# Attention, expert routing and a two-layer network in one kernel: first pair, last unit and first two expert slots rearranged

## The diff under test

- Opening: the first unit's scores are made product by product (high parts first) and begin when the high parts are split. Fillers go from 8 to 6 and from 8 to 5. VectorE scales the embedding rows between the first maxima and the first masks, and forms its constants in unit 3 and no longer in unit 1. Pair 1's last group is split by ScalarE ahead of unit 0's copies. The embedding's load is issued after the first queries.
- Last pair: some score banks are reassigned. The last unit turns its last keys and makes its PV in a bank of its own, and both its turns stand ahead of the PV of the unit before. The ranks of group 3 move ahead of two output matmuls.
- First slots: rows 0 to 127 of `x_sorted` are blanked during pair 0, and slot 0's load waits for the scatters alone. The blanking of experts 2 to 7 is issued after slot 0's load has landed, and slot 2's load waits for it. Slot 1 has its own row buffer and split buffers. Slot 0's low part is used last, slot 1 is turned in the middle of slot 0's first layer, and slot 0's hidden rows are turned in the middle of slot 1's. `warm_up` takes 31 and 3 matmuls in place of 34 and 7.

```diff
-WARM, WARM_SPLIT = 34, 7
+WARM, WARM_SPLIT = 31, 3
...
+        place[0] = work_at + 4 * XC
+        x_row1 = at("x_row1", [P, XC])
...
-        FIRST_BANKS = (5, 6, 0)
+        FIRST_BANKS = (5, 6, 4)
...
-        RANK_BANKS = (OUT_BANK, OUT_BANK, OUT_BANK, 4, 5)
+        RANK_BANKS = (OUT_BANK, OUT_BANK, OUT_BANK, QK_BANK, OUT_BANK)
...
-            return {2: 1, 3: 2, 4: 0}.get(j, OUT_BANK) if n == PAIRS - 1 else OUT_BANK
+            return {1: QK_BANK, 2: 1, 3: 2, 4: 0}.get(j, OUT_BANK) if n == PAIRS - 1 else OUT_BANK
+
+        def s_bank(n, j, h):
+
+            return S_BANK[1] if n == PAIRS - 1 and is_tail(n, j) else S_BANK[h]
+
+        def is_last(n, j):
...
+        def m_bank(n, j):
+
+            return S_BANK[1] + 1 if is_last(n, j) else M_BANK
...
+        def is_second(i):
+            return isinstance(i, int) and i == 1
+
+        def row_of(i):
+            return x_row1 if is_second(i) else x_row
+
+        def turned_of(i):
+            return (x2_hi[1][:, :, 0:P], x2_lo[0][:, :, 0:P]) if is_second(i) else (xT_hi[:, :, :], xT_lo[:, :, :])
+
+        def wait_row(eng, i):
+
+            if is_second(i):
+                eng.wait_ge(xs1_in, 16)
+            else:
+                eng.wait_ge(xs_in, 16 if static(i) else i * 16)
...
-                sp.dma_start(emb_row[:, :], emb).then_inc(params_in, 16)
 
             load_q(sp, 0, 0, (const_ready, 1), first_params)
+            sp.dma_start(emb_row[:, :], emb).then_inc(params_in, 16)
...
+                        sp.wait_ge(blank_ready, 1)
+                        sp.dma_start(x_sorted[0:P, :], stage[:, 3, 0:XC]).then_inc(blank_in, 16)
...
             for e in range(EXPERTS):
+                if e == 2:
+                    sp.wait_ge(xs_in, 16)
                 row = sp.value_load(zero_at[0:1, e:e + 1], min_val=0, max_val=EXPERTS * CAP)
...
+            nc.gpsimd.memset(stage[:, 3, 0:XC], 0.0).then_inc(blank_ready, 1)
...
-            busy(FILL)
+            busy(FILL - 2)
...
+            def opening_scores():
+
+                queries, keys = q_parts(0), k_parts(0)
+                order = ((0, 0), (1, 0), (0, 1))
+                for a, (q, k) in enumerate(order):
+                    if a == 0:
+                        pe.wait_ge(split_hi, GROUPS_PREP)
+                    else:
+                        pe.wait_ge(split_lo, 1 if a == 1 else GROUPS_PREP)
+                    for h in range(2):
+                        rows = slice(h * HEAD, (h + 1) * HEAD)
+                        for s in range(2):
+                            first = s * HALF - h * TAIL
+                            parts = [(0, HALF, first)] if first >= 0 else [(0, TAIL, MAIN * P), (TAIL, HALF, 0)]
+                            for i, (lo, hi, at_k) in enumerate(parts):
+                                last = mm(bank[:, S_BANK[h] + s, lo:hi], queries[q][rows, 0:P],
+                                          keys[rows, k, at_k:at_k + hi - lo], a == 0 and i == 0,
+                                          a == 2 and i == len(parts) - 1)
+                        if a == 2:
+                            last.then_inc(scores_ready, 1)
...
+                    if n == PAIRS - 1 and j == 0:
+                        last_no = tile_no(*last_main(n, j), 1)
+                    elif n == PAIRS - 1 and j == 1:
+                        last_no = tile_no(n, 0) if h else tile_no(n - 1, MAIN)
...
-                    dst = bank[:, S_BANK[h] + s, 0:HALF]
+                    dst = bank[:, s_bank(n, j, h) + s, 0:HALF]
...
-                if not static(n) or j >= 2:
+                if is_last(n, j):
+                    pass
+                elif not static(n) or j >= 2:
...
-                turn(bank[:, M_BANK, P:2 * P], probs[(UNITS * n + j) % 2][:, MAIN * P:WIDE]).then_inc(probs_turned, 1)
+                turn(bank[:, m_bank(n, j), P:2 * P], probs[(UNITS * n + j) % 2][:, MAIN * P:WIDE]).then_inc(probs_turned, 1)
...
+                if turn_bank(n, j) == QK_BANK:
+                    pe.wait_ge(split_lo, GROUPS_PREP * PAIRS)
+                elif m < PAIRS:
...
+                    if not more:
+                        turn_probs(n, j, 1)
+                        turn_out(n, UNITS - 3)
                     values_before(n, par, half, j)
-                    if not is_tail(n, j):
+                    if more and not is_tail(n, j):
                         turn_probs(n, j, 1)
...
-            busy(FILL)
-            scores(0, 0, 0, 0, 0)
-            scores(0, 0, 0, 0, 1)
+            busy(FILL - 3, S_BANK[1] + 1)
+            opening_scores()
             for g, b in enumerate(SECOND_BANKS):
                 prep(1, 1, 0, g, b)
             busy(FILL // 2)
             for n in range(PAIRS):
                 pair(n, n % 2, n // 2)
             last_pair = PAIRS - 1
-            turn_out(last_pair, UNITS - 3)
             values(last_pair, 1, PAIRS // 2 - 1, UNITS - 1, 1)
+            rank(3)
...
-            def first(half_at, s):
-                for c in range(DC):
+            def first(i, half_at, s):
+                hi, lo = turned_of(i)
+                jobs = [(n3, c) for c in range(DC) for n3 in range(3)]
+                if static(i) and s == 0:
+
+                    jobs = [(n3, c) for c in range(DC) for n3 in range(2)] + [(2, c) for c in range(DC)]
+                for k, (n3, c) in enumerate(jobs):
+                    if static(i) and s == 0 and k == 2 * DC:
+                        pe.wait_ge(xs_lo, i + 1)
                     col = c * FF + s * D
-                    for x, w in ((xT_hi, col), (xT_hi, WHALF + col), (xT_lo, col)):
-                        last = mm(bank[:, H_BANK[s], :], x[:, c, :], flat[:, ds(half_at + w, D)],
-                                  c == 0 and x is xT_hi and w == col, c == DC - 1 and x is xT_lo)
+                    last = mm(bank[:, H_BANK[s], :], (hi, hi, lo)[n3][:, c, :], flat[:, ds(half_at + (WHALF if n3 == 1 else 0) + col, D)],
...
-                first(half_at, 1)
+                if static(i):
+                    pe.wait_ge(xs_hi, i + 1)
+                else:
+                    pe.wait_ge(xs_lo, i + 1)
+                if is_second(i):
+                    pe.wait_ge(h_ready, 1)
+                first(i, half_at, 0)
+                if static(i):
+                    turn_slot(1)
+                if is_second(i):
+                    turn_h(0, 0)
+                    turn_h(0, 1)
+                first(i, half_at, 1)
...
-                if more:
+                if more and not static(i):
                     turn_slot(i + 1)
-                turn_h(i, 0)
-                turn_h(i, 1)
+                if not static(i):
+                    turn_h(i, 0)
+                    turn_h(i, 1)
                 for tt in early_tiles(i):
...
+                    if (n, j) == (0, 1):
+                        split(1, 1, 2)
...
+                        if static(i):
+                            split_slot(1)
                         square_slot(i + 1)
-                if more:
+                if more and not static(i):
                     split_slot(i + 1)
                 for s in range(2):
...
+                if not is_second(i):
+                    act.wait_ge(squared, i)
                 row = act.value_load(slot_row[0:1, ds(i, 1)], min_val=0, max_val=EXPERTS * CAP + P)
-                act.dma_start(x_row[:, :], x_sorted[ds(row, P), :]).then_inc(xs_in, 16)
+                act.dma_start(row_of(i)[:, :], x_sorted[ds(row, P), :]).then_inc(xs1_in if is_second(i) else xs_in, 16)
...
             act.wait_ge(scattered, 16 * TT)
-            act.wait_ge(zeroed[0], 16)
             act.dma_start(x_row[:, :], x_sorted[0:P, :]).then_inc(xs_in, 16)
+            for e in range(2):
+                act.wait_ge(zeroed[e], 16)
+            act.wait_ge(table_ready, 1)
+            load_slot(1)
             split_slot(0)
             act.wait_ge(xs_in, 16)
-            nc.scalar.activation(square[:, :].rearrange("p (c n) -> p c n", c=DC), x_data, ACT.Square, accum_out=ssq_slot[:, 0:1]).then_inc(squared, 1)
-            act.wait_ge(zeroed[1], 16)
-            act.wait_ge(table_ready, 1)
-            load_slot(1)
...
+                    if (n, j) == (0, 0):
+                        scale_rows()
                     for h in heads_of(n, j):
...
+                    if (n, j) == (0, 3):
                         constants()
...
-                V.tensor_tensor(emb_n[:, 2:3], emb_n[:, 0:1], emb_n[:, 3:4], ALU.mult).then_inc(setup_mid, 1)
+                V.scalar_tensor_tensor(out=emb_n[:, 2:3], in0=emb_n[:, 0:1], scalar=emb_n[:, 3:4], in1=emb_n[:, 1:2],
+                                       op0=ALU.mult, op1=ALU.add).then_inc(setup_mid, 1)
                 dve.wait_ge(setup_mid, 1)
-                V.tensor_tensor(emb_n[:, 3:4], emb_n[:, 2:3], emb_n[:, 1:2], ALU.add).then_inc(setup_mid, 1)
+                V.tensor_scalar(emb_n[:, 3:4], emb_n[:, 2:3], 0.5, 1e-6, ALU.mult, ALU.add).then_inc(setup_mid, 1)
                 dve.wait_ge(setup_mid, 2)
```

(62 more changed lines are left out.)

38 lines of the change are left out of this document (16 added, 22 removed).

## The computation

```python
# attention: q, k, v are (4, 8, 576, 64), fp32
scores = scale * np.matmul(q, k.transpose(0, 1, 3, 2))
thresh = np.max(scores, axis=-1, keepdims=True) - tau
scores = np.where(scores >= thresh, scores, -1000000000.0)
attn = np.exp(scores - max);  attn = attn / (sum + 1e-09)
x = (attn @ v).transpose(0, 2, 1, 3).reshape(2304, 512)
# experts: each token goes to the expert of its largest logit (E = 8, F = 1024)
logits = xn @ en.T / tau                  # rows and embeddings divided by their norms
for e in range(E):
    mask = expert_idx == e
    h = np.maximum(x[mask] @ w1[e], 0.0)
    out[mask] = gate_w[mask, None] * (h @ w2[e])
# second network: 512 -> 2048 -> 512
h = x @ w_in
g = np.maximum(h, 0.0) + alpha * np.minimum(h, 0.0)
return g @ w_out
```

## Baseline

| what | value |
|---|---|
| time, median of 3 runs | 1034.76 us (1034.29 to 1036.34) |
| profiled execution: time, span | 1037.3 us, 1035.6 us |
| TensorE busy | 1014.5 us, 98% of the span |
| VectorE, ScalarE, GpSimd busy | 527.6, 391.7, 337.2 us |
| mean granted TensorE clock | 0.995 |
| chain that ended last, by engine | TensorE 95%, VectorE 2%, DMA 1%, ScalarE 1% |

### Profiler output for the unedited kernel

The page is one execution under the profiler, slowest core; times in us unless marked ns, Lnnn a source line. Parts: engine busy times, 40 slices in busy tenths (PEclk is TensorE's granted clock), DMA queues, the critical chain, the costliest instruction groups (busy, mean ns, idle before and its releaser), DMA issues.

```text
span 1035.6 us, 19609 instructions
## 1 busy us (share of the span) xinstructions
PE 1014.5 (98%) x6574; PEld 893.2 (86%) x6575; DVE 527.6 (51%) x1203; ACT 391.7 (38%) x814; POOL 337.2 (33%) x445
## 2 busy tenths in 40 slices
PE   8999999999999799999999999999999999999997
PEld 7889998998898678888888889999999899999996
DVE  5888888888887322222222227543444344444442
ACT  5777777777775122222223224221111111211111
POOL 2223344222112887799775451010010000100101
PEclk9999999999999999999999999999999999999999
DMA  5866866777652654466545344000000000000000
GB/s 119 195 169 141 201 182 160 202 176 179 157 140 77 232 190 157 166 207 204 182 152 190 100 162 145 32 32 31 1 31 31 2 29 30 30 0 0 31 1 30
DMA packets 103504, 116.39 MB, mean 112 GB/s; under 512 B 70268, under 2 KB 70300, under 8 KB 102916
## 3 DMA queue, kind: packets, MB, share of 16 engines
q1 hardware_dynamic: 88308, 87.52, 30.8%
q10 hardware_dynamic: 10976, 13.67, 4.2%
q0 software_dynamic: 4144, 14.20, 3.7%
HBM read 68.53 MB, written 18.82 MB: 84 GB/s over the span
## 4 chain that ended last, share of the span: by engine, by line
PE 95%; DVE 2%; DMA 1%; issue 1%; ACT 1%; POOL 0%; POOLq 0%; DVEq 0%
PE bank L701 83%; PE bank L704 13%; DMA x_sorted<-X,pos 0%; DVE probs L1344 0%; DVE neg_max L1336 0%; DMA x_row<-x_sorted 0%; ACT probs L1111 0%; POOLq L86 0%; DVE q_st L1361 0%; POOL out L694 0%; DVE k_st L1365 0%; DVE xT_lo L1591 0%; ACT o_row L1300 0%; ACT q_st L1127 0%; DVE q_lo L1361 0%
## 5 line engine op out<-in xcount | busy, mean ns | idle before, releaser
L701 PE MATMUL bank<-x_hi,ring 128*128 128x384 f32 x768 | 210.5, 337 | 0.0
L701 PE MATMUL bank<-ring,g_hi 128*128 128x512 f32 x576 | 179.1, 392 | 0.0
L1277 ACT ACTIVATE g_hi<-act 128x384 fp32r<-128x384 f32 x96 | 50.4, 525 | 298.6 <-DVE act L1687 296.1
L604 POOL TENSOR_TENSOR ring<-stage,ring 128x2048 fp32r<-128x2048 f32 x32 | 147.2, 4598 | 4.7
L701 PEld LDWEIGHTS bank<-x_hi,ring 128*128 128x128 f32 x768 | 140.2, 188 | 3.5
L1684 DVE TENSOR_SCALAR neg<-bank,alpha_col 128x384 f32<-128x384 f32 x96 | 59.2, 616 | 150.9 <-PE bank L701 150.9
L701 PE MATMUL bank<-x_lo,ring 128*128 128x384 f32 x384 | 128.9, 336 | 0.0
L1336 DVE TENSOR_REDUCE neg_max<-bank 128x1 f32<-128x576 f32 x144 | 104.3, 753 | 42.4 <-PE bank L701 41.3
L1111 ACT ACTIVATE probs<-bank,neg_max 128x576 f32<-128x576 f32 x144 | 103.2, 742 | 54.8 <-DVE neg_max L1336 54.8
L701 PEld LDWEIGHTS bank<-ring,g_hi 128*128 128x128 f32 x576 | 106.8, 188 | 18.7 <-DVE g_lo L1635 0.3
L701 PE MATMUL bank<-k_st,q_st 128*128 128x288 f32 (+5 forms) x696 | 114.7, 306 | 3.3 <-DVE probs L1344 1.8
(11 more groups left out here) (183 smaller groups left out, 1418.1 us busy)
## 6 DMA issues: line engine op xcount, KB each, us to landing
stage<-in_moe_w SPq DMA_DIRECT2D x32, 1024.0 KB, 5.3
k_st<-k_both SPq DMA_DIRECT2D x60, 288.0 KB, 4.6
x_row<-x_sorted ACTq DMA_DIRECT2D x23, 296.0 KB, 2.9
y_sorted<-y_row ACTq DMA_DIRECT2D x21, 256.5 KB, 2.7
q_st<-q_hi SPq DMA_DIRECT2D x30, 160.0 KB, 2.8
q_st<-q_lo SPq DMA_DIRECT2D x30, 160.0 KB, 2.8
qraw<-in_q SPq DMA_DIRECT2D x16, 256.0 KB, 3.2
vraw<-in_v SPq DMA_DIRECT2D x16, 256.0 KB, 4.8
```

The lines of the kernel that those rows point to most:

```text
L604: nc.gpsimd.tensor_tensor(lo, src, hi.bitcast(F32), ALU.subtract).then_inc(piece_lo, 2)
L701: return nc.tensor.matmul(dst, lhsT, rhs, start=start, stop=stop)
L1277: nc.scalar.activation(g_hi[f % 3][:, :], act2[f % 2][:, :], ACT.Copy).then_inc(g_hi_ready, 1)
```

## Expected

TensorE, busy for 98% of the span, was taken to bound the kernel. The terms 1.4 + 1.1 + 0.4 + 0.9 + 1.2 made 5.0 us, 4.5 kept: 1030.3 us, 8 in 10 between 1027.8 and 1032.8 us.

## Measured

Run time went down by 0.71%.

The changed kernel takes 1027.45 us, the median of four runs (1026.30 to 1029.01), where the kernel before takes 1034.54 us beside it (1034.29 to 1036.34). The ratio is 0.9929 with a 95% interval of 0.9911 to 0.9947. The profiled execution of the changed kernel took 1029.01 us with a span of 1027.3 us; its trace is compared here with the one of before (span 1035.6 us).

The account below looks back on a forecast made before the run.

Parts of the forecast that it names:

- That brings the scatters about 1.1 us forward.: Handover to the experts: last unit's PV skips a 0.87 us wait, a 1.31 us PV leaves the routing chain; 1.1 us.
- The opening, 1.4 us: Opening of the attention: moved scaling (0.53 us) and a 0.95 us mask wait were counted as 0.5 + 0.9 us gained.
- Less contention from six later blanking transfers, 0.4 us: Handover: six blanking transfers move behind the first row load, for whose data TensorE waits 3.06 us; 0.4 us gained.
- The feared delay through those transfers: Late transfers delay expert 1's weights and slot 2's rows by 7 us; with low clock 1038 us; slower: 0.04.
- The shorter warm-up, 0.9 us: Handover: four of seven warm-up matmuls go, saving only their full-speed time, 4 x 8.00/34 = 0.9 us.
- The feared prolonged low clock: Thinner warm-up may keep TensorE at low clock longer; with the late transfers 3 us more, 1038 us; slower: 0.04.
- Slot 1 ready early, 1.2 us: First slots: own buffers ready slot 1 when slot 0's first layer ends, removing a 1.03 us wait and issue time; 1.2 us.

## Afterwards

### Why the prediction was wrong

The forecast was 1030.3 us with a range from 1027.8 to 1032.8, and 1027.45 us was measured. The direction and the places were right: TensorE bounds the kernel, the gain arises at the end of the attention and at the first expert slots, and it reaches the end unchanged. From slot 2 to the last group of the second network every trace takes 642.4 to 642.5 us.

The main cause of the gain is the end of the attention together with the first two expert slots. With only the last pair's part in the kernel it took 1031.97 us where the kernel before took 1035.12, and with only the slots' part 1031.95 us. The whole took 1029.45 us beside them, and the opening alone 1034.67 us. The last pair's part issues the last scatter 2.4 to 2.9 us sooner after pair 14's last mask; the slots' part shortens the stretch from slot 0's transposed rows to slot 2's first ReLU, 28.57 us before and 25.20 us after, by 3.4 us.

A low stretch is, below, a time in which TensorE ran at the lower of its two levels (1.2 and not 2.4 GHz).

- **The step that failed: "That brings the scatters about 1.1 us forward."** The sum took 1.1 us from a wait of 0.87 us ahead of the last unit's PV and a PV of 1.31 us that leaves the front of the routing chain, and gave no working for it. The place was right and the size was not. From the last mask of pair 14 to the last scatter 32.67 to 32.69 us pass in three kernels with the old last unit and 29.7 to 30.3 us in nine with the new: 2.35 us in the compared pair of traces, 2.9 us at best. The 0.87 us wait is worth nothing of it: from the first reduction of the routing to the positions of the first scatter 3.09 us pass with it and 3.08 us without. The PV and the new order are left with 1.27 us, more than the forecast's whole term. Two pieces of the same part were overlooked. With the old score banks put back 0.7 us came back ahead of the last masks. With the bank of one output matmul put back a wait of 0.73 us came back, and the last scatter stood 0.97 us later than in traces that are otherwise alike. Both lie in 310 to 331 us, ahead of the rows that the forecast used. The changed kernel's compared trace does not show all of the 2.9 us because its routing waits 0.67 us for transfers of rows, a wait that the trace of before does not have.
- **The opening, 1.4 us: no gain that can be measured.** The opening part alone gave a ratio of 0.9994 (0.9984 to 1.0005). In the compared pair VectorE's first maxima start at 12.33 us where they started at 12.36, since the scores come later, and the 0.53 us scaling between maxima and masks puts the first mask 1.11 us behind the start of the exponentials where it was 0.84. The 0.95 us wait for a mask stayed. In traces without a low stretch between 15 and 30 us the ninth mask stands at 30.4 to 30.5 us with the part and at 31.07 us in the only one without it (31.4 us with the part and 8 and 8 fillers): 0.6 us at best. Against that stand low clocks. None of 74 runs of kernels without the part had a mean granted clock under 0.994; 13 of 62 with it had, down to 0.985, though five of these are of a kernel that meets a low stretch elsewhere too. Which piece of the part brings them was not tested; with more fillers the kernel took 1028.13 and 1029.00 us, no less.
- **Less contention from six later blanking transfers, 0.4 us: not shown.** With the old blanking put back the load of slot 0's rows followed the last scatter by 3.27 us, as in the changed kernel (3.26 us), and the time was 1028.28 us. The feared delay through those transfers did not show either.
- **The shorter warm-up, 0.9 us: 0.8 to 1.7 us, for another reason in part.** From the transposes of slot 0's rows to the first real matmul 2.4 us passed at full clock before, 3.27 us at low clock, and 1.55 us after. Putting back 34 and 7 warm-up matmuls cost only 0.5 us there; about 0.3 us more is the start on the high part. The three matmuls fewer ahead of the rows had no term in the forecast. In the one trace of the kernel with 34 these held the rows up by 1.2 to 1.8 us, mostly because they took 10.48 us at a low clock where 8.00 us were measured before. The feared prolonged low clock did not hit the real work in the trace after: it fell on the warm-up matmuls that run while the rows are on their way.
- **Slot 1 ready early, 1.2 us: 1.65 us.** Over the traces the stretch from the first real matmul to slot 2's first ReLU went from 25.05 to 25.96 us down to 23.5 to 23.65 us, but for one trace with a low stretch there (25.2 us). With the buffers kept but the order put back the kernel took 1031.45 us, and in its trace the stretch was 28.0 us. There TensorE idled 1.34 and 1.02 us, and a low stretch followed.

The terms as read from the traces make 0 to 0.6 + 2.35 to 2.9 + 0 + 0.8 to 1.7 + 1.65, or 4.8 to 6.9 us, where the forecast kept 4.5. All 13 timed runs of the changed kernel have a mean of 1028.8 us, 6.2 us below the mean of 25 runs of the kernel before, 1035.0 us. The first four gave 7.1 us and the nine later ones 5.7 us (ratio 0.9945, 0.9927 to 0.9964). So how far the measured time lies from the forecast is in part the luck of those four runs: their mean granted clock was 0.996, that of the nine 0.9936.

What stays open: why one kernel's opening meets a low stretch in one run and not in the next, and what decides whether it falls on fillers or on real work. Also open is what makes pairs 8 and 12 of the attention take 19.7 to 21.3 us in different traces. Nearly all of the spread from 276.1 to 279.0 us between pair 0's and pair 14's last masks lies in these two pairs. In all 14 traces the granted clock was 1.00 from 30 to 330 us, and where the two pairs are long TensorE idles up to 1.4 us ahead of scores, by a releaser that the profile does not name.

### What to carry to other kernels

When a change rearranges the end of a stage, read every wait from the first line that it touches to the release, not only the one that looks costliest: the forecast missed 0.7 us from score banks and 1.0 us from one bank in rows just ahead of those it used, and it counted a 0.87 us wait that the scatters never waited for. Cut the traces at marks that all kernels share and compare stretches over several traces before a difference is explained: two traces gave 2.1 us for the blanking, and putting it back cost nothing that could be measured. Compare the mean granted clock of the runs too, before a change of a few tenths of a per cent is called a gain. Idle of about 1 us on TensorE between two dependent pieces can cost more than itself, so give it other real work, as the hidden rows of slot 0 between the halves of slot 1's first layer.

### What the runs showed of the hardware

- Low stretches of TensorE's clock go with much of the spread of this kernel: 1025.08 us at a mean clock of 0.999 against 1034.15 us at 0.988. In the opening kernels without one reached the ninth mask at 30.4 to 31.4 us, kernels with 10 us at the low level at 34.3 us.
- Where the low stretch falls matters. On 31 warm-up matmuls that ran while the rows were on their way (8.93 us instead of 7.30) it cost little; with 9.65 us for the 31 the rows were turned up to 1.0 us late. In a row of real ones two slow matmuls took 1.08 us instead of 0.63, all of it lost.
- The wait from the issue of the last scatter to the load that follows its landing varies from 3.26 to 5.28 us for the same transfers, over 14 traces.
- The load of 128 rows (296 KB) that follows took 2.80 to 3.43 us from its issue to the transposes that waited for it, over five traces.
